# First w_in tile of the next stretch ahead of the last w_ch2 tile, in a fused attention and MLP kernel

### Which function is being tuned?

```python
# attention with decay: B=4, H=8, S=768, D=48
state = alpha_t * state + outer(k_t, v_t);  y_t = q_t @ state
x = y with its heads side by side                 # (4, 768, 384)
# gated convolution MLP, d_ff 1024
h = relu(x @ w_in)
conv = sum(conv_w[k] * h shifted by k - 1 for k in range(3))
x2 = (h * sigmoid(conv)) @ w_out
# layer norm and MLP, d_ff 1536
out = x2 + relu(norm(x2) * g_ln @ w_ch1) @ w_ch2
```

### What was edited?

The first w_in tile of the next stretch goes, on all engines, ahead of the last w_ch2 tile of this one (`next_hid`); the list of the next stretch then begins without it. For all stretches but the first, the first gate tile stands ahead of the second w_in tile instead of between its two outer taps. The turning of the next chunk's keys moves from the end of the stretch to behind the fourth w_in tile of the next. On ScalarE the code of `hid` becomes a function, `middle_tap`, with the same instructions.

```diff
@@ -127,16 +127,18 @@
             if g > 0 and f == 2:
                 mlp += [("store", j) for j in range(TPW)]
             stages = []
-            if f < FT1:
+            if f < FT1 and (g == 0 or f > 0):
                 stages.append(("hid", f))
             if 1 <= f <= FT1:
                 stages.append(("gate", f - 1))
-            mlp += stages[::-1] if f == FT1 - 1 else stages
+            mlp += stages[::-1] if f == FT1 - 1 or g > 0 and f == 1 else stages
             if f >= LAG:
                 mlp.append(("proj", f - LAG))
         mlp += [("cx", c) for c in range(CT)]
         mlp += [("z", 0), ("yt", 0), ("z", 1), ("z", 2)]
         for f in range(LAG, FT2 + LAG):
+            if f == FT2 + LAG - 1 and g + 1 < NWIN:
+                mlp.append(("next_hid", 0))
             mlp.append(("proj2", f - LAG))
             if f < FT2:
                 mlp.append(("z", f))
@@ -147,13 +149,12 @@
             if f == LAG + 8:
                 mlp += [("stat", j) for j in range(TPW)]
         mlp += [("res", j) for j in range(TPW)]
-        if An < NCHUNK:
-            mlp.append(("kt", An))
 
         def inverses(n):
             return [("inv", (n, i)) for i in range(NI)]
 
-        beside = {("proj", FT1 - LAG): [("a", Bc)],
+        beside = {("hid", 3): [("kt", A)],
+                  ("proj", FT1 - LAG): [("a", Bc)],
                   ("proj", FT1 - 2): [("sc", A)],
                   ("cx", CT - 1): [("out", A), ("upd", A)] + inverses(Bc)[:2],
                   ("z", 0): [("state", A), ("x", A)],
@@ -638,6 +639,23 @@
                 o = (g % NW) * W + j * P
                 act.dma_start(out[g // NW:g // NW + 1, o:o + P, :].rearrange("b s c -> s (b c)"), xrows[:, j, :]).then_inc(stored, 16)
 
+            def middle_tap(g, n):
+
+                act.wait_ge(h_done, tiles1(g, n + 1))
+
+                act.wait_ge(g_done, max(tiles1(g, n + 1 - NH), 0))
+                if tiles1(g, n) == 0:
+                    act.wait_ge(s_border, 2)
+                w = g % NW
+                nc.scalar.activation(h[:, tiles1(g, n) % NH, 1:W + 2], ps_h[n % 2][:, w:w + W + 1], ACT.Relu).then_inc(h_copied, 1)
+
+                act.wait_ge(h_copied, tiles1(g, n + 1))
+                act.wait_ge(glo_done, tiles1(g, max(n - LAG + 1, 0)))
+                if n < LAG:
+                    act.wait_ge(blocks_turned, g * CT)
+                nc.scalar.activation(cv[:, n % LAG, :], h[:, tiles1(g, n) % NH, 1 + w:1 + w + W], ACT.Copy,
+                                     scale=taps[:, 1, n:n + 1]).then_inc(tap1_done, 1)
+
             def run(g, plan):
                 for what, n in plan:
                     if what == "stage":
@@ -658,21 +676,9 @@
                         nc.scalar.activation(xt_hi[:, :, o:o + P], banks(n)[1][:, 0:C].rearrange("p (c t) -> p c t", c=CT),
                                              ACT.Copy).then_inc(xhi_done, 1)
                     elif what == "hid":
-
-                        act.wait_ge(h_done, tiles1(g, n + 1))
-
-                        act.wait_ge(g_done, max(tiles1(g, n + 1 - NH), 0))
-                        if tiles1(g, n) == 0:
-                            act.wait_ge(s_border, 2)
-                        w = g % NW
-                        nc.scalar.activation(h[:, tiles1(g, n) % NH, 1:W + 2], ps_h[n % 2][:, w:w + W + 1], ACT.Relu).then_inc(h_copied, 1)
-
-                        act.wait_ge(h_copied, tiles1(g, n + 1))
-                        act.wait_ge(glo_done, tiles1(g, max(n - LAG + 1, 0)))
-                        if n < LAG:
-                            act.wait_ge(blocks_turned, g * CT)
-                        nc.scalar.activation(cv[:, n % LAG, :], h[:, tiles1(g, n) % NH, 1 + w:1 + w + W], ACT.Copy,
-                                             scale=taps[:, 1, n:n + 1]).then_inc(tap1_done, 1)
+                        middle_tap(g, n)
+                    elif what == "next_hid":
+                        middle_tap(g + 1, n)
                     elif what == "gate":
                         act.wait_ge(taps_done, 2 * tiles1(g, n) + 2)
                         nc.scalar.activation(cv[:, n % LAG, :], cv[:, n % LAG, :], ACT.Sigmoid).then_inc(gate_done, 1)
@@ -879,11 +885,14 @@
                     elif what == "hid":
 
                         outer_tap(g, n, 0)
-                        if n == 1:
+                        if n == 1 and g == 0:
                             gate_high(g, 0)
                         outer_tap(g, n, 1)
+                    elif what == "next_hid":
+                        outer_tap(g + 1, n, 0)
+                        outer_tap(g + 1, n, 1)
                     elif what == "gate":
-                        if n > 0:
+                        if g + n > 0:
                             gate_high(g, n)
                         dve.wait_ge(ghi_done, tiles1(g, n + 1))
                         nc.vector.tensor_tensor(g_lo[:, n % LAG, :], cv[:, n % LAG, :], g_hi[:, n % LAG, :].bitcast(F32),
@@ -1186,6 +1195,8 @@
                 for what, n in plan:
                     if what in stages:
                         stages[what](g, n)
+                    elif what == "next_hid":
+                        hid(g + 1, n)
 
             pe.wait_ge(s_const, CONSTS)
             run(0, FIRST)
```

### Where does the old version spend its time?

One profiled execution on the slowest core, in us unless ns is written; L12 is line 12 of the kernel. 1 busy time (PEld: TensorE's weight loads), 2 busy tenths in 40 slices (PEclk: granted clock), 3 DMA queues, 4 the chain that ended last, 5 costly groups with the idle time before them and its releaser, 6 DMA issues.

```text
span 625.2 us, 13426 instructions
## 1 busy us (share of the span) xinstructions
PE 611.6 (98%) x5337; PEld 590.2 (94%) x5337; DVE 508.3 (81%) x908; ACT 248.4 (40%) x533; POOL 93.9 (15%) x159
## 2 busy tenths in 40 slices
PE   6899999999999999999999999999999999999998
PEld 5799999999999999999999999999999999999897
DVE  7899889999978999689996999779996898239422
ACT  2563533554135432454313642354324442145313
POOL 2760343400011000200002000110002000010001
PEclk9999999999999999999999999999999999999999
DMA  9953226441375124640273412751157500301031
GB/s 232 237 158 116 72 59 150 106 122 41 103 169 152 21 61 116 142 131 26 72 175 89 123 39 62 181 150 19 39 157 153 137 0 15 77 0 39 1 76 38
DMA packets 156712, 60.27 MB, mean 96 GB/s; under 512 B 117327, under 2 KB 152938, under 8 KB 156650
## 3 DMA queue, kind: packets, MB, share of 16 engines
q1 hardware_dynamic: 147168, 46.82, 32.4%
q10 hardware_dynamic: 9482, 12.60, 6.0%
HBM read 46.02 MB, written 13.37 MB: 95 GB/s over the span
## 4 chain that ended last, share of the span: by engine, by line
PE 62%; DVE 24%; issue 5%; ACT 3%; SPq 3%; DMA 2%; ACTq 0%; DVEq 0%
PE bank L1123 8%; PE bank L1124 7%; PE bank L1129 7%; DVE cv L756 7%; PE bank L1152 7%; PE bank L1157 7%; PE bank L1153 6%; DVE cv L764 5%; DVE g_lo L889 3%; DVE g_hi L768 3%; PE bank L982 3%; PE bank L1011 3%; PE bank L1063 2%; PE bank L1069 2%; PE bank L1064 2%
## 5 line engine op out<-in xcount | busy, mean ns | idle before, releaser
L693 ACT ACTIVATE g_hi<-bank 128x384 fp32r<-128x384 f32 x96 | 47.5, 495 | 169.3 <-PE bank L1129 169.3
L903 DVE SCALAR_TENSOR_TENSOR g_lo<-bank,g_hi 128x384 fp32r<-128x384 f32 x96 | 51.5, 538 | 64.5 <-ACT g_hi L693 64.4
L1123 PE MATMUL bank<-x_hi,w_ch_hi 128*128 128x384 f32 x288 | 100.2, 348 | 0.0
L1124 PE MATMUL bank<-x_hi,w_ch_lo 128*128 128x384 f32 x288 | 96.4, 335 | 0.0
L756 DVE SCALAR_TENSOR_TENSOR cv<-h,small_t,cv 128x384 f32<-128x384 f32 x128 | 78.8, 616 | 15.2 <-ACT cv L674 9.2
L1152 PE MATMUL bank<-w_ch_hi,g_hi 128*128 128x384 f32 x264 | 89.0, 337 | 0.0
L1153 PE MATMUL bank<-w_ch_lo,g_hi 128*128 128x384 f32 x264 | 88.3, 334 | 0.0
L597 POOL TENSOR_SCALAR_AFFINE_SELECT sc<-sc 128x512 f32<-128x512 f32 x48 | 30.4, 657 | 355.6 <-ACT sc L650 355.6
L842 DVE RECIPROCAL k_main<-decay 128x128 f32<-128x128 f32 x88 | 75.7, 913 | 3.1 <-issue 3.1
L1088 PE MATMUL bank<-g_hi,w_out_hi 128*128 128x384 f32 x192 | 66.2, 345 | 1.9 <-DVE g_hi L768 1.7
L1063 PE MATMUL bank<-xt_hi,w_in_hi 128*128 128x386 f32 x192 | 65.4, 341 | 0.4 <-ACT xt_hi L658 0.4
(11 more groups left out here) (123 smaller groups left out, 1148.4 us busy)
## 6 DMA issues: line engine op xcount, KB each, us to landing
a_in<-in_alpha_dram SPq DMA_DIRECT2D x74, 96.0 KB, 2.5
q_in<-in_q_dram SPq DMA_DIRECT2D x72, 96.0 KB, 2.4
k_in<-in_k_dram SPq DMA_DIRECT2D x72, 96.0 KB, 2.5
loaded<-in_moe_w_ch_dram ACTq DMA_DIRECT2D x12, 384.0 KB, 3.4
row_blocks<-scratch SPq DMA_DIRECT2D x8, 576.0 KB, 3.1
scratch<-row_blocks SPq DMA_DIRECT2D x32, 144.0 KB, 4.1
out_dram<-scratch ACTq DMA_DIRECT2D x24, 192.0 KB, 2.8
v_in<-in_v_dram SPq DMA_DIRECT2D x22, 192.0 KB, 3.5
```

Source lines behind the costliest of these rows:

```text
L1123: pe.matmul(dst, hi[:, wcols], x2_hi[:, c, :], start=c == 0, stop=False)
L1124: pe.matmul(dst, lo[:, wcols], x2_hi[:, c, :], start=False, stop=False)
```

### What were the times without the change?

| | |
|---|---|
| time, median of 3 runs | 624.83 us (624.0 to 625.45) |
| profiled execution, its own time | 626.99 us |
| its span | 625.2 us |
| TensorE matmul busy | 611.6 us, 98% |
| TensorE weight load busy | 590.2 us, 94% |
| VectorE busy | 508.3 us, 81% |
| ScalarE busy | 248.4 us, 40% |
| GpSimd busy | 93.9 us, 15% |
| weight load of w_out tiles idle until VectorE's high part of the gate | 3.1 us in 5 places, longest 1.1 |
| outer taps (L756) idle until the middle tap | 9.2 us |

### What did the forecast say?

The prediction took VectorE to pace the w_in stage, so its added boundary idle time delays the stage end. Losses of 2.4 + 0.7 - 0.3 us, less some slack, gave about 2.3 on 624.83: 627.1 us, range 625.0 to 629.0.

### What happened to the run time?

The kernel now needs 0.55% more time.

The changed kernel takes 628.53 us (627.77 to 630.27, 6 runs) against 624.75 us (624.0 to 625.95, 6 runs) of the kernel before: a ratio of 1.0055, with a 95% interval of 1.004 to 1.007. It is slower by 3.4 us by the ratio, 3.8 us by the medians.

A forecast was written before the change was run, and what follows sets the result against it.

The forecast's parts named there:

- TensorE does not wait at a boundary, so the earlier tile wins it nothing: Boundary between stretches: TensorE has no waits there for the new order to remove; it waits only 0.34 us at the last gate tile.
- VectorE idles 0.38 us more at every boundary, 1.69 us instead of 1.31: Boundary: residual adds now stand behind the first w_in tile's taps, so VectorE idles 1.69 us after xt_lo, 0.38 more than before.
- Where the next stretch opens a row, the moved tile waits 0.39 us for xt_lo: Row-opening boundary: the moved w_in tile's third pass would start at 194.11 but waits for xt_lo until 194.50, adding 0.39 us.
- Three boundaries lose 0.8 us: Three boundaries where the next stretch opens a batch row: about 0.8 us lost at each, 2.4 us in the sum.
- Three boundaries inside a row lose 0.2 to 0.4 us, and some slack is to be taken off: Three boundaries not opening a batch row: 0.2 to 0.4 us lost after some slack, entered as 0.7 us in the sum.
- The last stretch gains 0.3 us, for it has no keys to turn: Last stretch: with no keys to turn, it was claimed to gain about 0.3 us.
- The turned keys, though they leave some 10 us later, still arrive in time: Fetch of the turned keys: starts some 10 us later but was expected to land before its use; no time was added.
- The sum, 2.3 us: Whole kernel: 2.4 + 0.7 - 0.3, less some slack, gives a loss of about 2.3 us on 624.83.

### Why was the prediction right: VectorE set the end of the stage?

The change is slower by 3.8 us (628.53 against 624.75 us, ratio 1.0055, interval 1.004 to 1.007). The main cause is what VectorE does at the boundary between stretches. With the first w_in tile moved forward, its outer taps stand ahead of the residual adds, and VectorE idles 1.7 us (2.07 us where the stretch opens a batch row) for them, where it had idled 1.3 us and used the rest for the adds and the key turning. Behind the boundary it works without a gap up to the wait for the last sigmoid, so the stage ends later by that difference. With 0.62 us of the idle time at each boundary filled by the key turning, the kernel took 2.8 us less. Beside it, at three boundaries TensorE waits 0.43 to 0.46 us for xt_lo, the low part of x turned for w_in.

- *TensorE does not wait at a boundary, so the earlier tile wins it nothing.* Right. With the keys turned in VectorE's idle time and xt_lo made first, the wait for xt_lo is gone, VectorE's idle time is down to 1.08 us, and the moved tile remains: 625.21 us, ratio 0.9993 (0.9976 to 1.001), no difference from the kernel before. That kernel also had xt_lo first, which the one before has not. Inside a row, where this plays no part, a stretch with the keys in the idle time took 72.58 us against 72.53 before: the moved tile won nothing.
- *VectorE idles 0.38 us more at every boundary, 1.69 us instead of 1.31.* Right: 1.66 to 1.68 us instead of 1.29 inside a row. With 0.62 us of that time filled by the keys the kernel took 625.76 us, 2.8 us less than the change. With the keys put back behind the residual adds, their old place, it took 629.15 us: it is the idle time that counts, not the keys' place in the stage.
- *Where the next stretch opens a row, the moved tile waits 0.39 us for xt_lo.* Right: 0.44 us. With xt_lo made ahead of the state operations alone the kernel took 626.68 us, and each of the three boundaries was 0.4 us shorter.
- *Three boundaries lose 0.8 us.* Right: from the first w_ch1 tile of one stretch to that of the next it took 74.30 against 73.52 us, 0.78.
- *Three boundaries inside a row lose 0.2 to 0.4 us, and some slack is to be taken off.* Too small: the sum took 0.7 us for the three. They lost 0.37 to 0.41 us each, and there was no slack: where both idle times can be compared they differ by 0.37 to 0.39 us, which arrived in full, though before TensorE's weight load showed no wait for the gate at the end of these stretches.
- *The last stretch gains 0.3 us, for it has no keys to turn.* Wrong. It changed by 0.02 us. Without attention work VectorE had idled there 2.56 us ahead of the residual adds and 2.15 + 0.26 us behind them, 4.97 us; after, it idles 4.82 us, in one piece. The forecast shows no working for the 0.3 us; 1.31 + 0.70 - 1.69 us gives it, which takes VectorE to be busy up to the adds as at the other boundaries. It was idle there, so almost no gain was to be had.
- *The turned keys, though they leave some 10 us later, still arrive in time.* Right: they are turned at 205.50 us against 195.99, and the profile after shows no wait for them in stretches 1 to 6, where the one before had two.
- *The sum, 2.3 us.* It is 1.3 us too small: 3 x 0.8 + 3 x 0.4 - 0 = 3.6 us against 2.4 + 0.7 - 0.3 less 0.5 of slack. Of this, 0.5 are the boundaries inside a row, 0.5 the slack taken off once more, and 0.3 the last stretch; all three erred the same way. The measured 628.53 us lie 1.4 us above the forecast 627.1, within its range, of which they use up most of the upper half.

The residual adds waited behind the taps. The Trainium skill states in "PSUM — Partial Sum Buffer", Engine vs sequencer instructions, that the queue of VectorE is strictly first in, first out. The trace agrees: the adds start at 197.26 us, right behind the taps, while the last w_ch2 tile had begun at 194.45 us and TensorE was at the next tile by 196.02.

The adds could not have filled the whole idle time, though. At the last boundary of the kernel before, where VectorE was free, the first add began 0.89 us after the w_ch2 tile (555.97 to 556.86). By that, as an estimate, an add could have begun at 195.34 us after the change, 0.66 us ahead of the taps at 196.00, and for the 1.41 us until then only the key turning was there to fill the gap.

Not tried: an add ahead of the taps, xt_lo first without the moved tile, the change at the boundaries inside a row alone, and the reordering of the first gate tile by itself.

### What carries over to other kernels?

Where one engine works without a gap up to the end of a stage, count all its idle time at the boundary before and after a reordering, and not only that ahead of one instruction. More idle time went into the time in full here (0.38 us gave 0.40), however busy TensorE looked; less of it than before did not always come back as a gain (1.04 against 1.29 us gave none inside a row). An item moved forward brings its consumers with it on every in-order engine; ask what stands behind them there, what filled the gap until then, and whether its own input is ready that early. If a filler can be put in front of the new wait (here 0.70 us of transposes), the loss can come back.

### What did the runs show of the hardware?

The wait of the state update for the keys' way through DRAM is there in some stretches and not in others that do the same work: two waits, of 0.49 and 0.81 us, in the profiled execution of before, one of 0.48 us in that with the keys behind the adds, none in stretches 1 to 6 of the other four kernels. In stretch 0 the changed kernel had one of 0.46 us, and two of the others had 0.23 and 0.17. With one profile of each kernel it stays open whether it belongs to a kernel or to an execution. Together with a lead-in that differed by up to 2.6 us (first w_ch1 weight load of stretch 0 between 70.35 and 72.92 us), this is as large as the effects studied, while stretches without such a wait agree within 0.03 us from one boundary to the next of the same kind.
